# Pair 0 of an attention kernel loaded with doubled columns and split by ACT and DVE, gathers behind one scatter, identity matmuls on TensorE

## What was changed

Pair 0 gets a way of its own. `first_in` and `first_ends`, both inside the memory of `pT_a`, take each head's rows with the 64 columns twice, by a source that repeats them. SP issues q and the ends, ACT issues tau and k. PE turns one head at a time, so that its 64 columns come out in both halves of the partitions, into the banks 4 to 7 and 2 to 3. ACT writes the high parts of all 128 partitions from there; DVE subtracts them in place or into the second plane. No POOL split and no spreading DMA is left for pair 0, and the semaphore counts of the other pairs drop by one pair. SP no longer waits for the turns of pair 0 ahead of `load_qk(1)`.

`BEFORE_PICKED` goes from 4 to 1. `keep_warm(count)` is new: products of the identity with itself into bank 0, which nobody reads. There are four ahead of pair 0's turns, four behind them, eight behind the small matmuls of the routing and five between `turn_rows(0)` and `up(0)`.

```diff
-    BEFORE_PICKED = 4
+    BEFORE_PICKED = 1
+    WARM_LOADS, WARM_SPLIT, WARM_ROWS, WARM_PICKED = 4, 4, 8, 5
...
+        twice_in = pT_a[:, :, :].rearrange("p j n -> p (j n)")
+        first_in = twice_in[:, 0:4 * JT * P].rearrange("p (x j w d) -> p x j w d", x=4, j=JT, w=2)
+        first_ends = twice_in[:, 4 * JT * P:4 * JT * P + 2 * P].rearrange("p (a w d) -> p a w d", a=2, w=2)
...
+        def twice(pairs, a):
+
+            return full_rows(pairs, 0)[:, a, :].rearrange("p (j d) -> p j d", j=JT).unsqueeze(2).to_broadcast([P, JT, 2, D])
...
-            load_qk(0)
-            sp.dma_start(tau_in[:, :], tau.rearrange("(o a) -> o a", o=1).to_broadcast([P, 1])).then_inc(s_tau, 16)
-            sp.wait_ge(raw_trans, 3)
+            for a in range(2):
+                sp.dma_start(first_in[:, 2 * a, :, :, :], twice(q_pairs, a)).then_inc(first_head[0][a], 16)
+                for x, src in enumerate((q_pairs, k_pairs)):
+                    sp.dma_start(first_ends[x * HALF:(x + 1) * HALF, a, :, :],
+                                 tail_rows(src, 0)[:, a, :].unsqueeze(1).to_broadcast([HALF, 2, D])
+                                 ).then_inc(first_tails[a], 16)
             load_qk(1)
             load_v(0)
-            for a in range(2):
-                spread_q(0, a)
-            for a in range(2):
-                spread_k(0, a)
...
-            for a in range(2):
-                split_q(0, a)
-            for a in range(2):
-                split_k(0, a)
...
+            def keep_warm(count):
+                for _ in range(count):
+                    pe.matmul(ps[:, 0, 0:P], ident[:, :], ident[:, :], start=True, stop=True)
...
-                    if w < 2:
-                        pe.wait_ge(q_spread[s][a], 16 * (p // 2 + 1))
-                        pe.wait_ge(k_spread[s][a], 16 * (p // 2 + 1))
+                    if w < 2 and p == 0:
+                        pe.wait_ge(first_low[a], 4)
+                    elif w < 2:
+                        pe.wait_ge(q_spread[s][a], 16 * ((p + 1) // 2))
+                        pe.wait_ge(k_spread[s][a], 16 * ((p + 1) // 2))
...
+            def split_first(a):
+                o = slice((1 - a) * HALF, (2 - a) * HALF)
+                dve.wait_ge(first_high[a], 1)
+                dve.scalar_tensor_tensor(out=q_dup0[:, a, 1, 0:JT * P], in0=first_bank(0, a), scalar=q_scale[:, 0:1],
+                                         in1=q_dup0[:, a, 0, 0:JT * P].bitcast(F32), op0=ALU.mult, op1=ALU.subtract
+                                         ).then_inc(first_low[a], 1)
+                dve.wait_ge(first_high[a], 2)
+                k_full = k_hl0[o, a, HALF:S]
+                dve.tensor_tensor(k_full, first_bank(1, a)[o, :], k_full.bitcast(F32), ALU.subtract).then_inc(first_low[a], 1)
...
+            act.dma_start(tau_in[:, :], tau.rearrange("(o a) -> o a", o=1).to_broadcast([P, 1])).then_inc(s_tau, 16)
+            for a in range(2):
+                act.dma_start(first_in[:, 2 * a + 1, :, :, :], twice(k_pairs, a)).then_inc(first_head[1][a], 16)
             act.wait_ge(s_ident, 1)
             act.activation(rec[:, 0:1], ident[:, 0:1], ACT.Exp).then_inc(act_loaded, 1)
             act.wait_ge(act_loaded, 1)
             act.wait_ge(s_tau_ready, 2)
-            copy_raw(0, 0)
-            copy_ends(0)
-            copy_raw(0, 1, ps[:, 4, :])
+            for a in range(2):
+                high_first(a)
```

More of the change, by code:

```diff
@@ L230, in attention_moe_mlp @@
         k_landed = [sem(f"k_landed{i}") for i in range(2)]
+        first_head = [[sem(f"first_{x}{a}") for a in range(2)] for x in "qk"]
+        first_tails = [sem(f"first_tails{a}") for a in range(2)]
+        first_trans = [sem(f"first_trans{a}") for a in range(2)]
+        first_high = [sem(f"first_high{a}") for a in range(2)]
+        first_low = [sem(f"first_low{a}") for a in range(2)]
         v_landed = [sem("v_landed0"), sem("v_landed1")]
@@ L792, in turn_ends, with turn_first, turn_first_ends, turn_raw @@
             def turn_ends(p):
-                pe.wait_ge(q_landed[p % 2], 48 * (p // 2 + 1))
-                pe.wait_ge(k_landed[p % 2], 48 * (p // 2 + 1))
+                pe.wait_ge(q_landed[p % 2], 48 * ((p + 1) // 2))
+                pe.wait_ge(k_landed[p % 2], 48 * ((p + 1) // 2))
                 pe.transpose(turn_bank[:, P:2 * P], ends_in[:, :, :].rearrange("p a d -> p (a d)"), ident[:, :]
                              ).then_inc(raw_trans, 1)
-            def turn_raw(p, x, bank=out_and_back):
+            def turn_first(x, a):
+                pe.wait_ge(first_head[x][a], 16)
+                for j in range(JT):
+                    mm = pe.transpose(first_bank(x, a)[:, j * P:(j + 1) * P],
+                                      first_in[:, 2 * a + x, j, :, :].rearrange("p w d -> p (w d)"), ident[:, :])
+                mm.then_inc(first_trans[a], 1)
+            def turn_first_ends(a):
+                pe.wait_ge(first_tails[a], 32)
+                pe.transpose(ps[:, 2 + a, 0:P], first_ends[:, a, :, :].rearrange("p w d -> p (w d)"), ident[:, :]
+                             ).then_inc(first_trans[a], 1)
+            def keep_warm(count):
+                for _ in range(count):
+                    pe.matmul(ps[:, 0, 0:P], ident[:, :], ident[:, :], start=True, stop=True)
+            def turn_raw(p, x):
                 src, landed = (q_in, q_landed) if x == 0 else (k_in, k_landed)
-                pe.wait_ge(landed[p % 2], 48 * (p // 2 + 1))
+                pe.wait_ge(landed[p % 2], 48 * ((p + 1) // 2))
                 for j in range(JT):
-                    mm = pe.transpose(bank[:, j * P:(j + 1) * P], src[:, j, :, :].rearrange("p a d -> p (a d)"),
+                    mm = pe.transpose(out_and_back[:, j * P:(j + 1) * P], src[:, j, :, :].rearrange("p a d -> p (a d)"),
                                       ident[:, :])
@@ L874, in _ @@
             pe.wait_ge(s_ident, 1)
-            turn_raw(0, 0)
-            turn_ends(0)
-            turn_raw(0, 1, ps[:, 4, :])
+            keep_warm(WARM_LOADS)
+            turn_first(0, 0)
+            turn_first(1, 0)
+            turn_first_ends(0)
+            turn_first(0, 1)
+            turn_first(1, 1)
+            turn_first_ends(1)
+            keep_warm(WARM_SPLIT)
             for p in range(PAIRS + 1):
@@ L1419, in copy_raw @@
+            def copy_raw(p, x):
+                act.wait_ge(raw_trans, 3 * (p - 1) + 1 + 2 * x)
+                if p >= 2:
+                    act.wait_ge((q_split, k_split)[x], 2 * (p - 1))
                 if x == 0:
[L1420 removed]
+                    cp = act.activation(q_raw[:, 0:JT * P], out_and_back[:, :], ACT.Copy, scale=q_scale[:, 0:1])
                 else:
[L1422 removed]
+                    cp = act.activation(k_raw[:, HALF:S], out_and_back[:, :], ACT.Copy)
@@ L1432, in copy_ends @@
                 act.activation(q_raw[:, JT * P:S], turn_bank[:, P:P + HALF], ACT.Copy, scale=q_scale[:, 0:1])
-                ends = k_raw[:, :].rearrange("p (x n) -> p x n", n=HALF)[:, 0:KX // HALF:S // HALF, :]
-                act.activation(ends, turn_bank[:, P + HALF:2 * P].unsqueeze(1).to_broadcast([P, 2, HALF]), ACT.Copy
+                act.activation(both_ends(k_raw[:, :]), turn_bank[:, P + HALF:2 * P].unsqueeze(1).to_broadcast([P, 2, HALF]), ACT.Copy
                                ).then_inc(raw_copied, 1)
```

77 lines of the change are left out of this document (48 added, 29 removed).

## The computation

```python
def _attn_ref(q, k, v, tau):              # 4 batches, 8 heads, 576 rows, 64 columns
    scores = scale * np.matmul(q, k.transpose(0, 1, 3, 2))
    thresh = np.max(scores, axis=-1, keepdims=True) - tau
    scores = np.where(scores >= thresh, scores, -1000000000.0)
    attn = np.exp(scores - np.max(scores, axis=-1, keepdims=True))
    attn = attn / (np.sum(attn, axis=-1, keepdims=True) + 1e-09)
    return np.matmul(attn, v)
# x = attention's output as 2304 tokens of 512
# _moe_ref: expert = argmax(x @ w_gate) of 8; out = gate * (relu(x @ w1[e]) @ w2[e]), hidden 1024
# _moe2_ref: h = x @ w_in (2048 wide); return (h - tanh(h)) @ w_out
```

## Baseline

| | us |
|---|---|
| median of 3 runs | 1130.61 (1130.21 to 1130.69) |
| the profiled execution | 1119.28 |
| its span, first to last instruction | 1117.5 |
| PE busy | 1046.8 (94%) |
| first score matmul begins | 19.91 |
| first expert matmul begins | 376.39 |

### Profiler output for the unedited kernel

How to read it: one execution, slowest core, us unless ns; L and a number is a source line. 1 busy time by engine, 2 the same in 40 slices (tenths; PEclk the granted TensorE clock), 3 DMA queues, 4 the chain that set the end, 5 groups by cost and what they waited for, 6 DMA issues and landing times.

```text
span 1117.5 us, 19613 instructions
## 1 busy us (share of the span) xinstructions
PE 1046.8 (94%) x6443; PEld 873.4 (78%) x6444; DVE 666.2 (60%) x1238; ACT 457.5 (41%) x867; POOL 771.9 (69%) x729
## 2 busy tenths in 40 slices
PE   3999999999985599999999999989999999999997
PEld 2677777777763488888888888879999999999995
DVE  2777777777765222322233225977777877777774
ACT  2677777777753121222122123423333333333332
POOL 6788888666630774986899802867677777776774
PEclk9999999999997699999999999989999999999999
DMA  4445464443473553653654622001010010100000
GB/s 97 117 124 129 100 169 113 121 114 86 122 275 111 187 200 122 197 188 130 217 199 151 217 86 63 12 9 39 0 38 19 19 38 0 38 19 19 19 13 26
DMA packets 98295, 110.13 MB, mean 99 GB/s; under 512 B 62464, under 2 KB 62464, under 8 KB 97728
## 3 DMA queue, kind: packets, MB, share of 16 engines
q1 hardware_dynamic: 84864, 79.74, 24.5%
q10 hardware_dynamic: 10256, 19.46, 5.0%
q0 software_dynamic: 3120, 10.24, 2.5%
HBM read 67.42 MB, written 27.32 MB: 85 GB/s over the span
## 4 chain that ended last, share of the span: by engine, by line
PE 77%; POOL 9%; DVE 6%; issue 5%; ACT 2%; DMA 1%; SPq 0%; POOLq 0%; ACTq 0%; DVEq 0%
PE ps L1032 17%; PE ps L1049 16%; PE ps L988 13%; PE ps L1010 12%; PE ps L858 5%; PE ps L837 4%; PE ps L823 4%; POOL k_low L618 2%; PE ps L998 2%; POOL q_dup L605 2%; POOL thresh L625 1%; PE ps L844 1%; PE ps L870 1%; PE ps L977 1%; POOL k_hl L616 1%
## 5 line engine op out<-in xcount | busy, mean ns | idle before, releaser
L1032 PEld LDWEIGHTS ps<-x2T,ring 128*128 128x128 f32 x1728 | 218.6, 193 | 11.5 <-DVE x2T L1286 6.3
L1032 PE MATMUL ps<-x2T,ring 128*128 128x256 f32 x1728 | 220.8, 285 | 5.5 <-DVE x2T L1286 5.5
L1049 PE MATMUL ps<-ring,gT 128*128 128x512 f32 x864 | 210.4, 392 | 1.6 <-DVE gT L1286 1.6
L1049 PEld LDWEIGHTS ps<-ring,gT 128*128 128x128 f32 x864 | 157.6, 188 | 32.7 <-issue 1.8
L769 POOL TENSOR_SCALAR x_sb<-h_sq 128x512 f32<-128x512 f32 x72 | 144.8, 2011 | 6.1
L988 PE MATMUL ps<-ring,xT 128*128 x600 | 145.6, 399 | 2.6 <-DVE xT L1286 2.6
L1010 PE MATMUL ps<-ring,hT 128*128 x600 | 143.0, 394 | 0.0
L766 POOL TENSOR_SCALAR poly<-h_sq 128x512 f32<-128x512 f32 x72 | 48.5, 674 | 134.8 <-ACT h_sq L1590 125.1
L570 POOL TENSOR_TENSOR ring<-x_sb,ring 128x2048 fp32r<-128x2048 f32 x30 | 138.3, 4609 | 2.5
L1117 DVE SCALAR_TENSOR_TENSOR probs<-ps,thresh,probs 128x576 f32<-128x576 f32 x144 | 115.6, 812 | 38.5 <-ACT probs L1439 25.5
L823 PE MATMUL ps<-k_hl,q_dup 128*128 128x288 f32 (+1 forms) x640 | 118.6, 316 | 16.2 <-DMA k_hl<-k_low 12.0
(11 more groups left out here) (162 smaller groups left out, 1480.6 us busy)
## 6 DMA issues: line engine op xcount, KB each, us to landing
x_sb<-in_moe_w_dram SPq DMA_DIRECT2D x26, 1024.0 KB, 5.8
q_dup<-q_dup SPq DMA_DIRECT2D x32, 288.0 KB, 3.5
x_sorted<-y_sb ACTq DMA_DIRECT2D x1, 6425.0 KB, 26.5
y_ranked<-y_sb ACTq DMA_DIRECT2D x25, 256.5 KB, 3.6
xs<-x_sorted ACTq DMA_DIRECT2D x22, 257.0 KB, 2.8
k_hl<-k_low SPq DMA_DIRECT2D x32, 160.0 KB, 2.4
xs<-y_ranked SPq DMA_DIRECT2D x8, 513.0 KB, 3.7
q_in<-in_q_dram SPq DMA_DIRECT2D x32, 128.0 KB, 2.7
```

The source lines that it names most:

```text
L1032: mm = pe.matmul(hid(b)[:, fc * GW:(fc + 1) * GW], ring[:, at:at + P], x2T[:, px, c, :], start=(c == 0 and px + pw == 0), stop=(c == DC - ...
L1049: mm = pe.matmul(out_bank(j), gT[:, b % 2, px, cols], ring[:, at:at + DM], start=(b == 0 and fc == 0 and px + pw == 0), stop=(b == NB - 1 ...
```

## Timing with the edit

Faster: a run takes 0.6% less time than it did.

The changed kernel takes 1121.8 us (median of seven runs, 1120.2 to 1122.46). The kernel before, with its runs beside it, takes 1128.0 (1125.75 to 1130.69, seven runs, the three of the 1130.61 among them). The ratio is 0.994, with a 95% interval of 0.9924 to 0.9956, so the change is faster by 6.2 us (0.6%). The forecast was 13.5 off 1130.61, 1117.1, with a range up to 1121.0: the result lies outside.

What follows compares the result with a forecast made beforehand. The prediction took TensorE (PE), busy 94%, as the bound, so only its gaps and slow stretches could give time. 8.5 us at the start plus 5.0 at the routing, 13.5 off 1130.61, gave 1117.1 us, range 1113.5 to 1121.0.

Steps and rivals of the forecast that it cites:

- the sum: Whole kernel: 8.5 for the start plus 5.0 for the routing, 13.5 us off every run's time, giving 1117.1.
- the start's 8.5: Pair 0's loads, turns and splits: first score from 19.91 to about 11.6, with POOL's setup 8.5 us saved.
- the routing's 5.0: Between attention and experts: earlier gather and earlier full clock end the first item's 24 matmuls at 379.9, not 384.93.
- What is late next: Second down projection: last scatter, metadata load and store let at most 5.05 us of the routing's gain pass.
- The 13 products: Routing: eight identity matmuls lie in PE's gap, five behind the turn delay the first expert matmul by 0.2 us.
- rival B: Start: it hangs on the loads, gaining 6.4 us, first score near 13.5; total 11.4, 1119.2 us; chance 12%.
- POOL's constants: Start: POOL's setup runs at once, no longer delaying the first threshold; returns at most 0.2 us.
- The gather, 3.3: Routing: with one scatter first, the first gather starts near 366.5, not 369.86; its rows are turned 3.3 us sooner.
- Rival E: Routing: POOL's 3.2 us ahead of its first indirect DMA recur before the gather; routing gives 0.5, 1121.6 us; chance 4%.
- The clock: First expert item: full clock near 375.3, about five us after 370.2; 24 matmuls end at 379.9, not 384.93.
- The tests I had set: Signs at start and routing: first score 11 to 12.5, gather within 1 us of first scatter's end, item 5.7 to 7.
- a later stage that doesn't move with PE: After the changed parts: named as one of the things that would make the prediction wrong; no size given.

Runs made afterwards that it cites:

- the repeated kernel: The kernel before, unchanged, run once more for a second trace: 1126.28 us, ratio 0.9973 against the same kernel beside it.
- the kernel with 8.09: The changed kernel without its thirteen identity products at the routing, the start's eight and one scatter first kept: 1111.63 us, ratio 0.9838.
- the bare start: Against the changed kernel: new load and split of pair 0 alone, no products anywhere, four scatters ahead of the gathers: 1111.02 us, ratio 0.9843.

## Review

### Why the prediction was wrong, by its steps

**The failed step is in the sum: that the 13.5 us saved ahead of the experts pass on to the end.** I noted that the runs took 11.3 us more than the profiled execution, said that both edits lie in parts that every run goes through, and took the same 13.5 off. The saving was there at the end of the first item's first projection (14.9). Behind it stands the hand-off from PE to ACT, for which the sum had nothing, and it took 10.7 and 2.9 us. Term by term, the start's 8.5 measured 17 alone (1128.99 to 1111.63), and the routing's 5.0 put on top measured 10 lost (1111.63 to 1121.8). The gap of 11.3 was itself a finding I passed by. The trace lacked a stall of about 7 us that the repeated kernel shows in the very stretch that the routing change touches. A saving ahead of it needn't come out behind it.

**"What is late next" named the wrong thing.** I looked for waits in the order of the program and found the last scatter, the metadata and the store, with a cap of 5.05 us on the second down projection. It never came to that: that projection starts at 407.80 with no wait named, 2.5 us later than in the earlier trace rows. There was no term for a hand-off from PE to ACT that the first trace shows at a normal price and that costs 10.7 here. Nor could that trace give one. The 13 products were priced by their time, 0.2 us, and cost 10 by their number.

**The start, 8.5.** Mis-sized slightly: first score at 12.56 against about 11.6, so 7.35. Head 1 was ready for turning at 9.02 and not 7.5. The loads hold it, so rival B described this part best. B's own sum is off: 10.2 with the 0.4, 2.5 and 1.6 that it names is 14.7 and not 13.5. Behind the turns I had the last low part and the identity matmuls reach the first score together. The first score needs only head 0's low parts, there at 9.65, so the identity matmuls were the bound. One took 0.48 (1.92 for four) and not 0.4, and without them the first maximum came 1.2 us sooner, which no median shows. POOL's constants gave 0.5 and not 0.2. And what I called the low clock of the start I had from durations (1.09 for four turns, as at 373.55, where the view has 0.50); for 4.7 to 7.9 us the view has 1.00.

**The gather, 3.3.** It moved by 2.9, near in size. From the list's end to the gather 0.83 us pass, not 0.3. And 1.9 of it didn't need the new order, since the first scatter's own start, which I held fixed, came 2.2 earlier with the new start. Rival E, that these 3.2 us come again, did not happen.

**The clock.** First item 6.22 us, inside my 5.7 to 7. Without products at the routing it is 7.46 to 8.54 in six traces, so they do what was wanted of them. The five us from 370.2 after which I let the clock rise stand in no row; before had six. Here it was up within the item's first 1.2 us (0.55 in 363.8 to 365, 1.00 from 365 to 370). The view of busy times by stretch shows a granted clock of 0.91 in the item (before, most of it was at 0.50), and then what the pause costs (columns as in the earlier trace rows):

```profile
363.79:370.00 6.21, 6.21 (x28) 5.09 (x28) 0.00 (x0) 0.00 (x0) 4.78 (x5) 0.91 0.55 213
370.00:387.00 17.00, 2.22 (x13) 1.34 (x10) 0.65 (x2) 2.47 (x5) 14.14 (x12) 0.65 0.51 182
```

By the Trainium skill ("TensorE: Matmul & The Clock Gate", section "Part 4: PE-mode transpose") turns don't count towards the full clock. These runs don't contradict it and don't show it: with turns alone ahead of it the first item took 7.46 to 8.09 us on the new start, with identity products 5.72 to 7.25. But without products PE also stood idle ahead of the turns, for 4.61 us in the kernel with 8.09.

**The tests I had set.** First score 11 to 12.5: missed by 0.06. First matmul 8.8 us behind the first scatter's start: it was 11.16, since that scatter itself begins earlier; from the positions it is 12.32 against 15.30. First gather within 1 us of the first scatter's end: it was 3.52, since the list comes 2.7 us behind that end, where I had 0.4. The rule "a later stage that doesn't move with PE" was the one that struck.

**The rivals.** None was the one. The measured 1121.8 lies nearest to E's 1121.6, by another mechanism: that is luck.

### What to carry to other kernels

When the runs take 11 us more than the trace, as here, the trace may be missing something, and the first run should be a second trace of the same kernel: the stretch where the two differ is where a saving may vanish. Work placed under a run of indirect scatters may not finish earlier at all, so a change there is judged by the first hand-off behind the last scatter, not by the instructions ahead of it. Filler matmuls had a price here that their time doesn't give: three wide ones on zeros held the same clock for 9 us less than thirteen small ones.

### What the runs showed of the chip that I had not expected

- During a run of indirect scatters PE's increments kept ACT waiting for 3 to 11 us, often for about 5 (5.11, 5.03, 4.96, 5.03, 5.14) or twice that (10.71, 10.01, 10.74). Released starts often stand about 5.6 us apart: 365.15, 370.71 and 376.34 with the wide products; 381.27, 386.97 and 392.59 in the repeated before. ACT's release of PE took under 0.1 us in the same microseconds (371.48 to 371.54).
- Thirteen products of 128 columns ahead of the experts cost 9 us more than three of 512, on zeros, that fill the same time (1121.8 against 1112.8).
- A trace of such a stretch loses semaphore records: 73 of 288 were left. Rows then read "remote" or "issue", and the chain says "another core" on a one-core program.
- POOL's first indirect DMA began 0.97 to 0.98 us behind its data in the eleven traces with the new start and 3.11 to 3.26 in the three with the old one; the kernel before and the bare start differ only in what runs 340 us earlier.
